# Attention scores: ten chunks split instead of eight, with ScalarE making k's high parts, and a new order of the norm sums and of the loads of v and w_in

## The edit

Ten chunks are split instead of eight, among other numbers than before. The high part of k moves from GpSimd to ScalarE, which makes it right behind the squares of the chunk; GpSimd's subtraction for k waits for it. The first half of chunk 22 is multiplied behind the norm sums instead of ahead of them. The first load of v, and with it all later loads of the same queue (w_in, w_out), is issued only when q's and k's chunk 21 have landed.

```diff
-SPLIT = (2, 5, 8, 11, 13, 16, 18, 19)
+SPLIT = (2, 4, 7, 9, 11, 13, 15, 16, 18, 19)
...
-        c_hi = sem("chunk_hi")
+        c_hi, c_khi = sem("chunk_q_hi"), sem("chunk_k_hi")
...
             for x, c in loads[2 * NQ:]:
                 chunk_load(x, c)
+            for x in (Q, K):
+                sp.wait_ge(d_qk[(NCH - 3) % NQ][x], qk_loaded(NCH - 3))
             sp.dma_start(v_rows[:, :, :], v[0:T, :].rearrange("(p b) c -> p b c", b=J)).then_inc(d_v0, 16)
             for n in range(NWC):
                 quarter_w_in1(n)
...
                 pool.tensor_copy(evens_odds(hi[:, Q]), turned_chunk(given[:, Q])).then_inc(c_hi, 1)
-                pool.tensor_copy(hi[:, K], given[:, K]).then_inc(c_hi, 1)
-                pool.wait_ge(c_hi, 2 * n + 1)
+                pool.wait_ge(c_hi, n + 1)
                 pool.tensor_tensor(evens_odds(lo[:, Q]), turned_chunk(given[:, Q]), evens_odds(hi[:, Q]).bitcast(F32), ALU.subtract).then_inc(c_lo, 1)
-                pool.wait_ge(c_hi, 2 * n + 2)
+                pool.wait_ge(c_khi, n + 1)
                 pool.tensor_tensor(lo[:, K], given[:, K], hi[:, K].bitcast(F32), ALU.subtract).then_inc(c_lo, 1)
...
+            def k_hi(c):
+
+                free_parts(act, c)
+                act.activation(part_chunk(c, 0)[:, K], raw_chunk(c)[:, K], ACT.Copy).then_inc(c_khi, 1)
+
             for c in range(NCH):
                 square(c)
+                if c in SPLIT:
+                    k_hi(c)
...
             for c in LATE_BOTH:
                 chunk(c, range(CB))
-            chunk(LATE[0], [0])
             q_sum()
             k_sum()
-            for c in LATE_PAIR + LATE[1:]:
+            for c in LATE[:1] + LATE_PAIR + LATE[1:]:
                 mm = chunk(c, [0])
             mm.then_inc(c_mm, 1)
```

## The program it belongs to

```python
qn = q / (np.linalg.norm(q, axis=1, keepdims=True) + 1e-06)   # norm over the 6016 rows
kn = k / (np.linalg.norm(k, axis=1, keepdims=True) + 1e-06)
s = kn.transpose(0, 2, 1) @ qn / tau                          # 256 x 256
a = softmax(s)                                                # rows of s
x = v @ a
h = x @ w_in;  g = elu(h);  x = g @ w_out                     # first layer
h = x @ w_in2; g = silu(h); out = g @ w_out2                  # second layer
```

## Baseline

| | us |
|---|---|
| median of 3 runs (lowest, highest) | 975.06 (974.76, 975.1) |
| profiled execution | 974.96 |
| its span in the profile | 973.2 |
| TensorE busy | 964.7 (99%) |
| VectorE busy | 806.2 (83%) |
| ScalarE busy | 767.6 (79%) |
| GpSimd busy | 102.6 (11%) |

### One profiled run, no edit

The page is one execution under the profiler, slowest core; times in us unless marked ns, Lnnn a source line. Parts: engine busy times, 40 slices in busy tenths (PEclk is TensorE's granted clock), DMA queues, the critical chain, the costliest instruction groups (busy, mean ns, idle before and its releaser), DMA issues.

```text
span 973.2 us, 13281 instructions
## 1 busy us (share of the span) xinstructions
PE 964.7 (99%) x4590; PEld 857.7 (88%) x4590; DVE 806.2 (83%) x952; ACT 767.6 (79%) x1139; POOL 102.6 (11%) x91
## 2 busy tenths in 40 slices
PE   9999999999999999999999999999999999999998
PEld 8888888888888888889999888888888888889997
DVE  7779889888888888887998798888878878878866
ACT  6687778888798888788889877867877777877864
POOL 6810000000000000000000111111111111111110
PEclk9999999999999999999999999999999999999999
DMA  9920301301302302202223223524514424332432
GB/s 361 344 42 1 66 22 22 103 22 44 103 22 44 101 0 57 87 1 54 77 81 85 79 97 104 124 69 132 124 61 141 103 82 120 103 98 84 118 103 76
DMA packets 138946, 86.58 MB, mean 89 GB/s; under 512 B 114176, under 2 KB 123392, under 8 KB 138880
## 3 DMA queue, kind: packets, MB, share of 16 engines
q1 hardware_dynamic: 138272, 85.25, 30.2%
q10 hardware_dynamic: 608, 0.49, 0.2%
HBM read 67.63 MB, written 18.09 MB: 88 GB/s over the span
## 4 chain that ended last, share of the span: by engine, by line
PE 92%; DVE 3%; DMA 2%; issue 1%; ACT 1%; SPq 1%; DVEq 0%; ACTq 0%
PE banks L1830 39%; PE banks L1923 32%; PE banks L1943 6%; PE banks L1702 6%; PE banks L1962 4%; PE banks L1812 4%; DMA early_qk<-k 2%; PE banks L1721 1%; SPq L531 1%; DVE early_square_sums L1129 0%; DVE h_second_tile L1440 0%; DVE m_sum L1589 0%; DVE g_sums_parts L1560 0%; ACT x_difference_parts L818 0%; ACT g_raw L955 0%
## 5 line engine op out<-in xcount | busy, mean ns | idle before, releaser
L1830 PE MATMUL banks<-x_difference_parts,a_w_in 128*128 128x512 f32 (+1 forms) x1056 | 281.4, 376 | 0.7 <-DVE h_second_tile L1440 0.5
L1923 PE MATMUL banks<-g_parts,w_out_parts 128*128 128x512 f32 (+1 forms) x960 | 228.3, 374 | 0.0
L1830 PEld LDWEIGHTS banks<-x_difference_parts,a_w_in 128*128 128x128 f32 x1056 | 199.2, 189 | 26.7 <-DVE h_second_tile L1440 3.6
L1830 PE MATMUL banks<-x_plain_parts,a_w_in 128*128 128x512 f32 (+1 forms) x792 | 211.2, 376 | 1.0 <-ACT banks L902 0.7
L1923 PEld LDWEIGHTS banks<-g_parts,w_out_parts 128*128 128x128 f32 x960 | 181.9, 190 | 20.2
L1830 PEld LDWEIGHTS banks<-x_plain_parts,a_w_in 128*128 128x128 f32 x792 | 149.3, 190 | 21.0 <-ACT banks L902 2.2
L707 POOL TENSOR_TENSOR g_parts<-g_raw,g_parts 128x512 fp32r<-128x512 f32 (+1 forms) x48 | 62.7, 1306 | 842.4 <-ACT g_parts L947 469.5
L1440 DVE TENSOR_TENSOR h_second_tile<-banks,fifth_product 128x1024 f32<-128x1024 f32 (+1 forms) x88 | 105.6, 1200 | 45.3 <-PE banks L1830 44.8
L1923 PE MATMUL banks<-g_parts,w_forms 128*128 128x512 f32 (+1 forms) x552 | 132.3, 376 | 0.0
L1923 PEld LDWEIGHTS banks<-g_parts,w_forms 128*128 128x128 f32 x552 | 104.6, 190 | 12.4
L1474 DVE TENSOR_TENSOR g_parts<-g_raw,g_parts 128x1024 fp32r<-128x1024 f32 (+1 forms) x88 | 105.4, 1198 | 9.3 <-ACT g_parts L965 6.1
(11 more groups left out here) (150 smaller groups left out, 1433.7 us busy)
## 6 DMA issues: line engine op xcount, KB each, us to landing
w_forms<-w_forms SPq DMA_DIRECT2D x24, 896.0 KB, 4.6
w_forms<-w_forms SPq DMA_DIRECT2D x23, 512.0 KB, 3.9
early_qk<-q SPq DMA_DIRECT2D x23, 256.0 KB, 7.8
early_qk<-k SPq DMA_DIRECT2D x22, 256.0 KB, 8.1
y_raw<-y_rows SPq DMA_DIRECT2D x10, 512.0 KB, 3.3
y_loaded<-y_raw SPq DMA_DIRECT2D x40, 128.0 KB, 3.2
out<-out_tile SPq DMA_DIRECT2D x40, 128.0 KB, 3.3
v_in<-v SPq DMA_DIRECT2D x36, 128.0 KB, 3.6
```

Of the source, the lines that this page charges most:

```text
L1830: mm = pe.matmul(dst[:, 0:p.n], weights(x), by_turns(tokens(y)), start=start and n == 0, stop=n == len(PARTS) - 1, skip_group_check=True)
L1923: mm = pe.matmul(y_bank(a, c)[:, 0:p.n], weights, by_turns(p.gp[:, y, h, 0:p.n]), start=first_of_bank, stop=last_of_bank)
```

## Expected

TensorE's work and the chain to the norm sums were taken to bound the stretch together: sums 0.75 us earlier, less 0.6 for the half chunk, plus up to 0.3 for better loads, gains 0.3 us: 974.7 us, range 973.5 to 975.9.

## On the chip

New time over old: 1.0021, so close to no change.

The changed kernel takes 976.96 us (median of 15 executions, 975.67 to 978.47), the kernel before, beside it, 975.1 us (15 executions, 974.43 to 975.55). The ratio is 1.0021, 95% interval 1.0014 to 1.0027: slower by 1.9 us, outside the forecast range of 973.5 to 975.9 and on the other side of no change.

The account below looks back on a forecast made before the run.

Parts of the forecast that it names:

- the sums then come at about 38.8 us: Chain from the last chunks over squares to the norm sums: sums 0.75 us earlier, and TensorE waits there.
- Chunk 20 earlier by 0.8 us: ScalarE's square of chunk 20, started at 33.30 us before: can start only about 0.8 us earlier, given ten high parts.
- held back loads bring chunk 20 up to 1.7 us earlier: Loads of q and k: holding back v and w_in may bring chunk 20 up to 1.7 us earlier.
- The estimate of 0.55 us for a copy: ScalarE's ten high parts: 0.55 us each, 5.5 us in all, about its idle time between loads.
- The half chunk behind the sums: 0.6 us: TensorE between sums and first exponentials, 0.21 us to spare: the moved half chunk (0.83 us) costs 0.6 us.
- Two more splits save 0.5 us: TensorE's work ahead of the norm sums: two more split chunks, 1.43 against 1.66 us each, save some 0.5 us.
- 38.1: TensorE reaches the norm sums near 38.1 us, 1.3 us earlier, through two more splits and the moved half chunk.
- The strongest way to slower: Loads limited by their own engines, chunk 20 no earlier, ScalarE behind with ten copies, half chunk in full: 975.9 us.

## Review

### Why the prediction was wrong

I predicted 974.7 us, 0.3 us faster; the change made the kernel 1.9 us slower, 976.96 against 975.1 us.

**The main cause.** The change keeps GpSimd at its subtractions until 40.4 us instead of 37.9, and there they collide with VectorE's two closing adds of the squares, which take both inputs from SBUF, the core's working memory, as GpSimd's subtraction does. The second add takes 1.48 us instead of 0.42. TensorE, whose next products stand behind the sums in its program and which has no half chunk ahead of them any more, stands 0.47 us for q's sum and 0.71 us for k's. With only GpSimd's last subtraction held until the adds were done, the kernel took 975.71 us: 0.69 of the 1.86 us were left, and 0.67 of the 1.21 us that the profile shows came back. With the half chunk ahead of the sums again besides, it took 975.27 us, not told apart from before; TensorE waited for neither sum, and the product of the weights and w_in started at 46.30 us, where it had started before (46.38).

What a slow add costs depends on the work that TensorE has ahead of it. In the kernel before, with two subtractions added on GpSimd so that they meet the closing adds, one add took 1.49 us, but TensorE was busy ahead of the sums until 39.79 us, and the kernel took 975.11 us, not told apart from before (in its profile the adds also began 0.56 us earlier, which hides a part). In the changed kernel with the half chunk ahead of the sums again both adds were hit, 1.38 and 1.49 us; TensorE still stood 0.60 us for k's sum, and the kernel took 976.07 us.

The Trainium skill, page "SBUF — State Buffer", section "Who interferes with whom", states that a VectorE instruction with two SBUF inputs contends with a GpSimd instruction that reads SBUF, that one with at most one SBUF input outside the 2-port modes does not, and that the later one waits until the other is done. The traces agree: the 23 full adds whose first input is in PSUM, where matmuls leave their results, have a median of 1.225 us before and after, beside a busy GpSimd in both, while the closing adds go from 0.42 to as much as 1.49 us. A closing add that met a subtraction ended 0.28 us behind the subtraction's end in each of the seven kernels where this happened, wherever it had begun, so it waits and doesn't just run slower.

**The step that failed: "the sums then come at about 38.8 us".** I had the sums 0.75 us earlier than before because chunk 20 would come earlier. For this I carried the two closing adds over at the length that they had when GpSimd was already idle, and never asked what GpSimd would be doing at 39 us with ten chunks instead of eight. The numbers were in the profile before: GpSimd's two copies and two subtractions take some 3.65 us per chunk, less the copy of 0.6 us that moves to ScalarE some 3.05 us, and ten chunks from 7.8 us on end near 38.3 us, just when the closing adds would have begun by my forecast. It took 3.27 us per chunk and ended at 40.42 us. Measured: q's sum at 39.35 us, k's at 40.76.

**Chunk 20 earlier by 0.8 us: too much.** I had held back loads bring chunk 20 up to 1.7 us earlier, and ScalarE's ten copies leave 0.8 us of it. Its square starts at 32.94 us, 0.36 us earlier than at 33.30, so the closing adds began 0.36 us earlier, 38.71 instead of 39.07. The estimate of 0.55 us for a copy held: the profile shows 0.61 us each, but the next operation starts 0.52 us behind the copy's start. The last copy ended at 32.53 us; for the 0.41 us that ScalarE then stood still the profile names no cause. Without the hold of the loads the square starts at 33.26 us, but over all profiles it spreads by 0.8 us without the hold and by 0.9 us with it, so what the hold brings is not shown.

**The half chunk behind the sums: 0.6 us, about right.** With GpSimd's last subtraction held, putting the half chunk ahead again starts the product 0.62 us earlier (46.30 instead of 46.92). Part of this may be the other collision, which stayed: with the half chunk behind the sums TensorE stood 0.46 us for q's add. The two are not separated.

**Two more splits save 0.5 us: nearly right for the products, lost in waits.** A pair of plain chunks takes 27.27 - 24.00 = 3.27 us, a pair of split ones 30.14 - 27.27 = 2.87 us, so two more splits save 0.4 us. But TensorE reached the sums at 39.35 - 0.47 = 38.88 us, not at 38.1. It stood 0.45 us for GpSimd's last part of chunk 16, a wait that the kernel before didn't have. Some 0.4 us more went near the start. With other chunks split, TensorE had multiplied three chunks when it had to wait for the load of chunk 5, until 11.67 us; before, it had multiplied four when it waited for chunk 6, until 12.96 us, and a plain chunk costs 1.6 to 1.7 us. After the change and before it:

```profile
11.67 3.69 PE L1729 MATMUL banks<-early_qk 128*128 128x256 f32 x16 [0.62 <-DMA early_qk<-k]
```

```profile
12.96 3.69 PE L1721 MATMUL banks<-early_qk 128*128 128x256 f32 x16 [0.17 <-DMA early_qk<-k]
```

**The strongest way to slower that I named was another one.** I had the loads limited by their own engines, chunk 20 no earlier and the half chunk paid in full, at 975.9 us. Chunk 20 did come only 0.36 us earlier, but this way had no slow add in it either, and stayed 1.06 us under the measured time. With the loads of v and w_in no longer held back the changed kernel took 976.63 us and the product started at 47.87 us (47.59 with the hold), so the hold was not where the time went.

**The part of the loss that the profile doesn't show.** The profiled spans differ by 1.2 us, the medians by 1.86. Of the changed kernel's 15 executions five took 978.0 to 978.5 us, at a mean granted clock of 0.997 to 0.998; the other ten, with a median of 976.4, are the ones like the profile. Without the hold of the loads three of eleven executions were above 978 us too; there TensorE stands 0.48 and 0.71 us; none above 976.1 with GpSimd's last subtraction held, where one of these waits is gone. The mean granted clock of the five is 0.0017 lower than that of the ten, and 0.0017 of 976 us is 1.7 us, about what they are longer; so a lower clock is the likely price. That the two waits bring it about is not shown: the profiled execution has a granted clock of 1.00 in that stretch, and no profile caught one of the five.

### What to carry to other kernels

When work is added to GpSimd, look at what VectorE does in the stretch of the trace into which GpSimd will now reach: a VectorE operation with two SBUF inputs beside a GpSimd operation that reads SBUF may wait for all of it, while one with an input in PSUM goes on undisturbed. A short operation on the chain (0.42 us here) can thus grow to 1.5 us, so either order GpSimd's operation behind it by a semaphore, as one wait did here, or keep work for the waiting engine ahead of it. And work moved from ahead of a wait to behind it pays only as far as what is waited for really comes earlier.

### What the runs showed of the hardware

The cost of the collision depends on where in GpSimd's operation the add arrives, and which of the two adds it hits changes from one kernel to the next: 0.58 and 1.48 us in the changed kernel, 0.43 and 1.49 in the kernel before with the collision added, 1.38 and 1.49 with the half chunk ahead. Where it ends does not change: 0.28 us behind the end of the GpSimd subtraction that it met, in all of these and in the other profiles with a collision (39.29 and 40.70 us in the changed kernel, behind 39.01 and 40.42). The add takes 0.42 us alone, so it pays for what is left of a subtraction of 1.3 us when it arrives. In three of the kernels a GpSimd subtraction that began while such an add was still running grew from 1.28 to 1.45 us, so both sides can be held.

TensorE's two stops of 0.47 and 0.71 us within 1.9 us went with a lower clock in one execution of three: the mean granted clock was 0.997 to 0.998 in the five executions at 978 us, 0.999 to 1.000 in the other ten. That the stops are the cause is not shown. The Trainium skill, page "TensorE: Matmul & The Clock Gate", section "What's actually happening", describes a gate between 1.2 and 2.4 GHz that follows how busy TensorE was; no trace here shows the lower level in that stretch. With three small products between the two sums no execution of eleven came above 977.31 us, which fits; but that run was made on another chip than the kernel without the hold, where three of eleven came above 978 us.
